# Adding the two halves of the attention output at the PSUM bank, and three reorderings in the mixer after it

### What is the reference?

```python
# attention: (4, 8, 1152, 64) -> queries pooled in pairs, 576 per head
q_pool = q.reshape(B, H, S // 2, 2, D).mean(axis=3)
attn = softmax(scale * q_pool @ k.T)
x = attn @ v                                   # to (4, 576, 512)
# mixer: d_ff 1024, the two halves are u and v
h = np.maximum(x @ w_in, 0.0)
u, v = h[..., :512], h[..., 512:]
v_n = (v - mean(v)) / sqrt(var(v) + 1e-6)
v_s = einsum('ts,bsd->btd', w_spatial, v_n) + b_spatial[None, :, None]
x = (u * v_s) @ w_out
# routing and experts: an expert for each token (the last one's is kept
# where the local gate is open), then p[e] * (relu(x @ w1[e]) @ w2[e])
```

### What does the change do?

In attention, ScalarE copies only the lower half of `acc` out, into the lower partitions of `out_t`; VectorE then reads the upper half from the bank and that copy, and writes their sum (`fold`), once for each of the four groups. `moved`, its DMAs and the two adds of a pair are gone; the bank is free after the fold. The stores wait for the folds. Of the rest of `w_in`, two of the four blocks that GpSimd subtracted at the end of attention go to VectorE.

In the mixer, the last token tile holds its 64 tokens twice instead of once and zeros. Thus the values of the last tile come out twice; the lower 64 partitions get the low part (`stack_values`), so that two matmuls take the place of three for that tile in `weigh_tokens`. The values of the next batch are split during the projection of the present one, `spread` and `rank` stand after two of the four gate blocks, and the routing tables are cleared earlier.

```diff
         def load_v(par, head):
             sp.dma_start(v_nat[par][:], v_d[head]).then_inc(v_loaded[par], 16)
-        def move(j, side):
-            first, last = ((0, T), (T, 2 * T))[side]
-            sp.wait_ge(s["acc_evac"], 4 * j + 2 * side + 3)
-            sp.dma_start(moved[:, first:last], out_t[DH:P, first:last]
-                         ).then_inc(s["b_moved" if side else "a_moved"], 16)
-
         def store_a(j):
-            sp.wait_ge(s["a_added"], j + 1)
+            sp.wait_ge(s["acc_evac"], 4 * j + 3)
             sp.dma_start(x_dram[j, 0], out_t[0:DH, 0:T]).then_inc(s["a_stored"], 16)
         def store_b(j):
-            sp.wait_ge(s["b_added"], j + 2)
+            sp.wait_ge(s["acc_evac"], 4 * j + 5)
             sp.dma_start(x_dram[j, 1, :, MAIN:T], out_t[0:DH, T:T + REM]).then_inc(s["b_stored"], 16)
             sp.dma_start(x_dram[j, 1, :, 0:MAIN], out_t[0:DH, T + REM:2 * T]).then_inc(s["b_stored"], 16)
...
             pair(j, True, True, True)
         pair(PAIRS - 2, True, False, True)
         pair(PAIRS - 1, True, False, False)
-        move(PAIRS - 1, 1)
         late(1)
-        store_a(PAIRS - 1)
         store_inverse(PAIRS - 1)
         store_b(PAIRS - 1)
         late(2)
...
             act.wait_ge(s["inverse_turned"], j + 2)
             nc.scalar.copy(inverse_t[:], misc[0:NT, 0:P]).then_inc(s["inverse_evac"], 1)
-        def acc_out(g, pair):
+        def low_out(g, pair):
             a, b = GROUPS[g][0:2]
-            if g in (0, 2):
-                stored, count = (("a_stored", 16), ("b_stored", 32))[g // 2]
-                act.wait_ge(s[stored], count * pair + 1)
             act.wait_ge(s["av_done"], 4 * pair + g + 1)
-            nc.scalar.copy(out_t[:, a:b], acc[:, 0:b - a]).then_inc(s["acc_evac"], 1)
+            nc.scalar.copy(out_t[DH:P, a:b], acc[DH:P, 0:b - a]).then_inc(s["acc_low"], 1)
         for m, bank in enumerate((misc, acc, ring[0])):
             prep_evac(0, 0, m, bank)
...
             tile = NT * j + n
             for g, pair, _ in group_steps(j, n, before, True):
-                acc_out(g, pair)
+                low_out(g, pair)
             if n == AHEAD:
                 fill(j)
             if n == 2 and before:
...
                 exp(tile + 2, (n + 2) % NT)
         def tail(j):
-            acc_out(2, j)
+            low_out(2, j)
             late()
             evac_inverse(j)
-            acc_out(3, j)
+            low_out(3, j)
         walk(act, step, tail)
...
             dve.wait_ge(s["inverse_turned"], j + 1)
             nc.vector.reciprocal(inverse[:], sums[:]).then_inc(s["inverse_ready"], 1)
-        def add_moved(j, side):
-
-            first, last = ((0, T), (T, 2 * T))[side]
-            dve.wait_ge(s["b_moved" if side else "a_moved"], 16 * (j + 1 + side))
-            nc.vector.tensor_tensor(out_t[0:DH, first:last], out_t[0:DH, first:last], moved[:, first:last],
-                                    ALU.add).then_inc(s["b_added" if side else "a_added"], 1)
+        def fold(g, pair):
+
+            a, b = GROUPS[g][0:2]
+            if g in (0, 2):
+                stored, count = (("a_stored", 16), ("b_stored", 32))[g // 2]
+                dve.wait_ge(s[stored], count * pair + 1)
+            dve.wait_ge(s["acc_low"], 4 * pair + g + 1)
+            nc.vector.tensor_tensor(out_t[0:DH, a:b], acc[0:DH, 0:b - a], out_t[DH:P, a:b], ALU.add
+                                    ).then_inc(s["acc_evac"], 1)
         def step(j, n, before, after):
             tile = NT * j + n
             cols = slice(n * P, (n + 1) * P)
+            for g, pair, _ in group_steps(j, n, before, True):
+                fold(g, pair)
             if n + 2 < NT or after:
                 less_scores(tile + 2, (n + 2) % NT)
             if n == 0 and before:
                 invert_sums(j - 1)
-                add_moved(j - 1, 0)
-            elif n == 4:
-                add_moved(j - 1, 1)
             elif n == 5:
                 take_sums(0, SHARED, j)
             elif n == 8:
...
                 nc.vector.tensor_tensor(
                     pt_l[:, 3 * c:3 * c + 3, cols], ring[c][:, 0:CK].rearrange("p (i r) -> p i r", i=3),
                     pt_h[:, 3 * c:3 * c + 3, cols].bitcast(F32), ALU.subtract).then_inc(s["low_done"], 1)
+            if n >= NT - 2 and not after:
+                late(n)
         def tail(j):
+            fold(2, j)
             invert_sums(j)
             late(0)
-            add_moved(j, 0)
             late(1)
-            add_moved(j, 1)
+            fold(3, j)
         walk(dve, step, tail)
...
         return small[half] if t % 2 == 0 else tall[half]
     MAIN = (QT - 1) * P
+
+    def tokens_of(part, t):
+
+        cols = part[:, :, t * P:(t + 1) * P]
+        return cols if t < QT - 1 else cols.rearrange("p k (i r) -> p k i r", i=2)
+
+    def tokens_from(t):
+
+        cols = x_part(t, 0)
+        return cols if t < QT - 1 else cols.unsqueeze(2).to_broadcast([P, KD, 2, REM])
     def sync_parts(sp):
         def load_x(b, t):
...
             if n == QT:
                 pool.wait_ge(att["win_hi"], KD)
                 pool.wait_ge(att["turned"], 3 * (9 * PAIRS - 9 + QT - 1))
-            k = n - QT
-            cols = slice(FH, DF)
-            nc.gpsimd.tensor_tensor(win_l[:, k, cols], win_raw[:, k, cols], win_h[:, k, cols].bitcast(F32),
-                                    ALU.subtract).then_inc(s["win_lo_v"], 1)
-            if n in (QT + 1, QT + 2):
-                normalise(0, n - QT - 1)
+            if n in (QT + 1, QT + 3):
+                normalise(0, (n - QT) // 2)
+            if n in (QT, QT + 3):
+                k = n - QT
+                cols = slice(FH, DF)
+                nc.gpsimd.tensor_tensor(win_l[:, k, cols], win_raw[:, k, cols], win_h[:, k, cols].bitcast(F32),
+                                        ALU.subtract).then_inc(s["win_lo_v"], 1)
         return normalise, late
...
             if t == 0 and isinstance(b, int) and b == 0:
                 pe.wait_ge(s["win_lo_v"], KD)
                 pe.wait_ge(att["neg_done"], 9 * PAIRS)
-            if t == QT - 1 and isinstance(b, int) and b == 0:
-                pe.wait_ge(s["zeroed"], 2)
             if t == 0 and not (isinstance(b, int) and b == 0):
                 pe.wait_ge(s["y_ready"], QT * (b - 1) + 1)
             pe.wait_ge(s["x_lo"], QT * b + t + 1)
...
             for t in range(QT):
                 v_tile(b, t)
-        def halves(out, terms):
-
+        def weigh_tokens(out, cols):
+
+            last = QT - 1
             for half in range(2):
-                cols = slice(half * HT, (half + 1) * HT)
-                mm = three(out[:, half, 0:HT], [(a, (bh[:, cols], bl[:, cols])) for a, (bh, bl) in terms])
+                tokens = slice(half * HT, (half + 1) * HT)
+                terms = [pair for t in range(last) for pair in (
+                    (val_h[:, t, cols], wsp_h[:, t, tokens]), (val_h[:, t, cols], wsp_l[:, t, tokens]),
+                    (val_l[:, t, cols], wsp_h[:, t, tokens]))]
+                terms += [(val_h[:, last, cols], wsp[:, last, tokens]) for wsp in (wsp_h, wsp_l)]
+                for i, (a, w) in enumerate(terms):
+                    mm = nc.tensor.matmul(out[:, half, 0:HT], a, w, start=(i == 0), stop=(i == len(terms) - 1))
             return mm
         def gate_half(b, m, half):
...
             if half == 1:
                 mm.then_inc(s["u_done"], 1)
-        def gates(b, start):
-            for m in range(start, KD):
+        def gates(b, ms):
+            for m in ms:
                 for half in range(2):
                     gate_half(b, m, half)
         def spatial(b, ms=range(KD)):
             for m in ms:
                 if m == 0:
-                    pe.wait_ge(s["val_lo"], b + 1)
+                    pe.wait_ge(s["val_stacked"], b + 1)
                 if m < 2:
                     pe.wait_ge(s["u_ready"], KD * (b + 1))
                 else:
                     pe.wait_ge(s["gated_ready"], KD * b + m - 1)
                 cols = slice(m * P, (m + 1) * P)
-                halves(wide[m % 2], [
-                    ((val_h[:, t, cols], val_l[:, t, cols]), (wsp_h[:, t], wsp_l[:, t]))
-                    for t in range(QT)]).then_inc(s["sp_done"], 1)
+                weigh_tokens(wide[m % 2], cols).then_inc(s["sp_done"], 1)
         def y_part(t, ks):
             cols = slice(t * P, (t + 1) * P)
...
             mm.then_inc(s["placed_done"], 1)
         values(0)
-        pe.wait_ge(s["zeroed"], ZEROED)
         pe.wait_ge(s["win_lo_u"], 1)
         pe.wait_ge(att["acc_evac"], 4 * PAIRS + 1)
...
         turn_wsp(KD)
         turn_wout()
         pe.wait_ge(s["wsp_lo"], QT)
+        pe.wait_ge(s["zeroed"], ZEROED)
         spatial(0, range(1))
         router_weights()
         spatial(0, range(1, KD - 1))
...
         def batch(b, more):
             values(b + 1)
             project(b)
-            gates(b + 1, 0)
+            gates(b + 1, range(2))
             spread(b)
```

(107 more changed lines are left out.)

### What did one profiled run look like?

The page is one execution under the profiler, slowest core; times in us unless marked ns, Lnnn a source line. Parts: engine busy times, 40 slices in busy tenths (PEclk is TensorE's granted clock), DMA queues, the critical chain, the costliest instruction groups (busy, mean ns, idle before and its releaser), DMA issues.

```text
span 1158.7 us, 23078 instructions
## 1 busy us (share of the span) xinstructions
PE 1067.9 (92%) x6937; PEld 977.5 (84%) x6938; DVE 726.1 (63%) x1268; ACT 597.0 (52%) x1184; POOL 584.9 (50%) x689
## 2 busy tenths in 40 slices
PE   5999999999999999999789999999839999899997
PEld 5999999999999999999679999999827887687885
DVE  3888888888888888888643273635626532733422
ACT  4777777777777777777342232324304322623211
POOL 5888888888988888987612102020213301411210
PEclk9999999999999999999888999999959999999999
DMA  5455444555443455542551112140247412530110
GB/s 191 149 173 163 139 127 123 153 157 172 151 145 114 125 163 165 167 132 75 125 144 46 37 38 86 36 159 1 78 144 266 157 36 66 210 127 28 36 46 23
DMA packets 94176, 135.43 MB, mean 117 GB/s; under 512 B 12654, under 2 KB 47742, under 8 KB 94144
## 3 DMA queue, kind: packets, MB, share of 16 engines
q1 hardware_dynamic: 64784, 62.49, 19.4%
q10 hardware_dynamic: 23376, 52.59, 14.3%
q0 software_dynamic: 5984, 19.95, 4.8%
HBM read 73.93 MB, written 57.40 MB: 113 GB/s over the span
## 4 chain that ended last, share of the span: by engine, by line
PE 67%; issue 10%; DVE 9%; POOL 7%; DMA 3%; ACT 2%; DVEq 2%; POOLq 0%; SPq 0%; ACTq 0%
PE scores L494 10%; PE second_ps L1764 10%; PE acc L519 9%; PE first_ps L1756 8%; PE ring L501 8%; PE wide L1001 7%; PE tall L1001 4%; PE smalls L1069 3%; PE tall L1069 3%; DVE pt_l L736 2%; DVE mid L733 1%; PE ht_ps L1748 1%; POOL pt_h L358 1%; POOL pt_l L361 1%; PE misc L461 1%
## 5 line engine op out<-in xcount | busy, mean ns | idle before, releaser
L682 DVE TENSOR_SCALAR_CACHE_REDUCE probs<-scores 128x1152 f32<-128x1152 f32 x144 | 194.9, 1354 | 92.6 <-PE scores L494 92.6
L501 PE MATMUL ring<-consts,probs 128*128 128x128 f32 x1296 | 183.3, 275 | 20.1 <-DVE pt_l L736 18.8
L494 PE MATMUL scores<-k_t,q_t 128*128 128x384 f32 x960 | 196.2, 342 | 3.6 <-DVE q_t L687 1.9
L599 ACT ACTIVATE probs<-probs,neg_max 128x1152 f32<-128x1152 f32 x144 | 180.8, 1256 | 0.4 <-DVE probs L682 0.3
L519 PE MATMUL acc<-pt_h,v_parts 128*128 128x256 f32 (+1 forms) x576 | 171.5, 319 | 8.3 <-POOL pt_l L361 7.7
L501 PEld LDWEIGHTS ring<-consts,probs 128*128 128x128 f32 x1296 | 149.5, 141 | 32.7 <-DVE pt_l L736 29.8
L494 PEld LDWEIGHTS scores<-k_t,q_t 128*128 128x128 f32 x960 | 165.5, 190 | 5.4 <-issue 2.3
L647 ACT CAST pt_h<-ring 128x384 fp32r<-128x384 f32 x288 | 137.2, 483 | 62.3 <-PE ring L501 59.5
L519 PE MATMUL acc<-pt_l,v_parts 128*128 128x256 f32 (+1 forms) x576 | 158.3, 296 | 0.0
L361 POOL TENSOR_TENSOR pt_l<-mid,pt_h 128x384 fp32r<-128x384 f32 x144 | 146.2, 1015 | 12.0
L736 DVE TENSOR_TENSOR pt_l<-ring,pt_h 128x384 fp32r<-128x384 f32 x288 | 145.2, 544 | 0.0
(11 more groups left out here) (237 smaller groups left out, 2396.7 us busy)
## 6 DMA issues: line engine op xcount, KB each, us to landing
sorted_tokens<-pad_row ACTq DMA_DIRECT2D x16, 2570.0 KB, 11.3
x_and_u<-moe_w POOLq DMA_DIRECT2D x10, 1024.0 KB, 6.3
k_nat<-k SPq DMA_DIRECT2D x32, 288.0 KB, 2.8
v_nat<-v SPq DMA_DIRECT2D x32, 288.0 KB, 4.6
q_nat<-q SPq DMA_DIRECT2D x32, 256.0 KB, 3.3
w_raw<-moe_w ACTq DMA_DIRECT2D x3, 2048.0 KB, 10.4
rows_in<-sorted_tokens SPq DMA_DIRECT2D x23, 257.0 KB, 2.7
moved<-out_t SPq DMA_DIRECT2D x32, 144.0 KB, 2.3
```

The lines of the kernel that those rows point to most:

```text
L494: mm = nc.tensor.matmul(scores[:, c, 0:CK], q_t[:, side, n + par], k_t[par][:, c * CK:(c + 1) * CK], start=(i == 0), stop=(i == len(terms) ...
L501: mm = nc.tensor.transpose(ring[c][:, i * P:(i + 1) * P], probs[n % 3][:, c, i * P:(i + 1) * P], ident)
L599: nc.scalar.activation(probs[n % 3][:], probs[n % 3][:], ACT.Exp, bias=neg_max[:, n % 3:n % 3 + 1], scale=-1.0, accum_out=row_sum[:, n:n + ...
L682: nc.vector.tensor_scalar(probs[n % 3][:], scores[:, :, 0:CK], -0.5 * DH ** -0.5, None, ALU.mult, ALU.min, accum_out=neg_max[:, n % 3:n % ...
```

### How long did it take before?

| | |
|---|---|
| time, median of 3 runs (lowest to highest) | 1162.63 us (1160.68 to 1165.55) |
| time of the profiled execution, and its span | 1160.34 us, 1158.7 us |
| TensorE busy | 1067.9 us, 92% of the span |
| VectorE busy | 726.1 us, 63% |
| ScalarE busy | 597.0 us, 52% |
| GpSimd busy | 584.9 us, 50% |
| 60 to 530 us, in attention (470 us): TensorE, VectorE, GpSimd busy | 450.25, 393.82, 404.55 us |
| chain that ended last, TensorE's share | 67% |

### Faster or slower?

Run time went down by 2.6%.

| | before | after |
|---|---|---|
| time, median (lowest to highest) | 1162.63 us (1160.68 to 1165.55) | 1132.05 us (1131.67 to 1133.09) |
| ratio, with its 95% interval | | 0.9736 (0.9702 to 0.9771) |
| profiled execution, its span | 1160.34 us, 1158.7 us | 1132.05 us, 1130.4 us |
| TensorE busy | 1067.9 us, 92% | 1064.8 us, 94% |
| VectorE busy | 726.1 us | 725.8 us |

A forecast was written before the change was run, and what follows sets the result against it. TensorE was taken to bound the kernel in both changed stages. The sum was 1162.6 + 5 (attention) - 12 (mixer), about 1156 us; with a little for the lighter VectorE queue, 1154 us, range 1136 to 1178.

The forecast's parts named there:

- The fold's waits: Attention: folds waiting for ScalarE's copy stall TensorE about 0.5 us at most folds, about 2 us per pair or 32 us.
- the sign of a term: Attention's net term: 0 to 12 us worse after the 18.8 us freed, taken as +5 us, so slower.
- VectorE's `pt_l`: Attention: almost all TensorE idle time is the transposes' wait for it, 18.8 us in 25 waits, up to all freed.
- two waits: Mixer: the gates' wait for the tables, 3.0 us, goes; the one for `x_parts`, 3.8 us, goes mostly.
- the wait for the routing tables: Mixer: the gates' wait for the tables, 3.0 us, goes, since nothing needs them so early.
- the wait for `x_parts`: Mixer: this 3.8 us wait goes mostly, as loads of tiles 2 and 3 no longer stand behind the last move.
- The saved matmuls: Mixer's spatial product: 28 matmuls instead of 30 per bank, 0.137 us each; 32 fewer save 4.4 us.
- Earlier splitting and ranking: Mixer: values split earlier and ranks moved under the gates remove about 2 us more.
- The way to the other side: Attention: folds delay `less_scores` over 1 us in all four steps per pair, 58 us of stalls, near 1185 us; slower 0.27.

### Why was the prediction wrong?

**The main cause.** The kernel is 30.6 us faster (1162.63 to 1132.05 us) mainly because TensorE waits less in attention's pairs and at the handover from attention to the mixer, and because, in the profiled execution, it no longer runs at half clock there. Both parts of the change bear on the handover, and their gains add up: with only the fold in attention the kernel gained 17.9 us, with only the mixer's part 12.6 us. By stage, in the profiled executions: 15.8 us come from the handover of attention to the mixer (last pair to the end of the first spatial product), 6.6 us from the other pairs, 3.5 us from the later batches, and 3.0 us from the start, by chance. The forecast was 8.6 us, so the direction was right and the size was not: the pairs account for some 12 us of the error and the handover for some 8.

**The fold's waits: mis-sized, and this turned the sign of a term.** A fold is VectorE's sum of the two halves of the output at the bank, four for a pair. The prediction said that a fold's wait for ScalarE's copy stalls TensorE by about 0.5 us at most folds, about 2 us for a pair or 32 us, and set attention at 5 us slower. The pairs became 6.6 us faster: 14 of them took 477.5 us before and 470.9 after, and in all the profiles 470.7 to 471.1 with the fold and 477.5 to 479.5 without. VectorE does wait for the copy, as the groups of VectorE show. Before (count, busy us, mean ns, then idle time before it and what ended it):

```profile
L682 DVE TENSOR_SCALAR_CACHE_REDUCE probs<-scores 128x1152 f32<-128x1152 f32 x144 | 194.9, 1354 | 92.6 <-PE scores L494 92.6
...
L712 DVE TENSOR_TENSOR out_t<-out_t,moved 64x576 f32<-64x576 f32 x33 | 41.6, 1261 | 1.5 <-DMA moved<-out_t 1.5
```

After:

```profile
L663 DVE TENSOR_SCALAR_CACHE_REDUCE probs<-scores 128x1152 f32<-128x1152 f32 x144 | 194.2, 1349 | 17.8 <-PE scores L481 13.8
...
L696 DVE TENSOR_TENSOR out_t<-acc,out_t 64x256 f32<-64x256 f32 (+1 forms) x64 | 28.8, 449 | 67.5 <-ACT out_t L602 67.4
```

The 64 folds wait 67.4 us for ScalarE's copy, about 1.1 us each. But VectorE waited for the scores at that very place before, 92.6 us ahead of `less_scores`, and only 17.8 us are left. The wait took the place of another one. The prediction laid the durations end to end and did not ask how long VectorE stood idle there anyway. It also put almost all of TensorE's idle time in attention down to VectorE's `pt_l`, 18.8 us, and left out 7.7 us of waits for GpSimd's part of it; after the change 1.2 and 0.7 us of the two are left. The price for TensorE is seen in its busy time over the same 13 pairs, before and then after (stretch, us, TensorE busy with its instructions, granted clock, DMA share, GB/s):

```profile
58.07:501.70 443.63, 424.49 (x3135) 1.00 0.50 146
```

```profile
55.07:492.32 437.25, 434.42 (x3133) 1.00 0.48 140
```

Idle time fell from 19.1 to 2.8 us, while busy time rose by 9.9 us for the same matmuls. Their ends are modelled, so short waits can hide in it. If all of the rise is put down to the folds, a pair saves 1.25 us and pays 0.76: an estimate of 12 us over 16 pairs where the prediction had 32.

**The handover was counted by two waits alone.** The prediction took 3.0 us for the wait for the routing tables and most of 3.8 us for the wait for `x_parts`, the split input of the mixer, as the list of waits had them. The first was right. Of the second only 1.7 us went in the whole change. With the fold alone it went altogether; 2.1 us are left where GpSimd is relieved and the last pair ends 2 us earlier. Two things were missing. First, GpSimd paced the last pair: before, TensorE waited 2.9 us there for GpSimd's part of `pt_l`, and with GpSimd's old share of `w_in` put back it waited 2.6 us and the pair took 33.1 us instead of 31.1; with the fold alone, GpSimd's share as before, it was again 2.6 and 33.1 us. Second, TensorE ran at half clock before. The windows of the trace before, from the last pair on, with the same columns:

```profile
535.60:566.50 30.90, 26.46 (x188) 1.00 0.56 139
566.50:573.40 6.90, 5.05 (x18) 0.51 0.04 10
573.40:580.20 6.80, 4.50 (x20) 1.00 0.84 211
580.20:587.00 6.80, 5.29 (x12) 0.50 0.48 124
...
614.40:621.20 6.80, 6.80 (x58) 1.00 0.34 95
621.20:628.00 6.80, 6.80 (x30) 0.50 0.21 59
```

and of the trace after:

```profile
526.00:557.10 31.10, 26.91 (x190) 1.00 0.55 129
557.10:574.60 17.50, 15.42 (x72) 1.00 0.68 185
...
600.00:606.80 6.80, 6.80 (x54) 1.00 0.23 66
```

Before, three stretches of 6.8 us have a granted clock of 0.50, 1.2 instead of 2.4 GHz. The first began within the wait of 2.9 us for GpSimd, the second within the wait of 3.8 us for `x_parts`, with TensorE busy for 26.46 of 30.90 us and for 4.50 of 6.80 us ahead of them; ahead of the third, in the first spatial product, it was busy throughout. After, there is none. What one costs is seen in 90 matmuls of the spatial product, which took 12.34 us in a later batch and, before, in the first batch, by the chain of waits:

```profile
622.79 14.43 PE wide L1001 x90
```

Over that whole stage, the five kernels with 28 matmuls to a bank agree: it takes 18.5 us with no such stretch, 20.1 us with 3.4 us of it and 21.6 us with 6.8 us. So one stretch of 6.8 us costs 3.1 us there, and the three at most about 9 us, of which nothing stands in the list of waits. The handover's 15.8 us then come out so, as an estimate: 4.7 us are the two waits, 2.1 us the shorter waits of the last pair (6.2 to 4.1 us), 1.1 us the saved matmuls of the first batch, and the 7.9 us left lie within the price of the half clock.

Outside the first spatial product the clock fell eight times in this part of the eight profiles, each time within a wait of 2.6 to 3.8 us or at most 1.4 us behind it. With the tables cleared late, it was behind a wait of 3.0 us; with the loads of x held back, behind one of 3.3 us. But the kernel before waited the same 3.0 us for its tables and kept its full clock. The stretch within the first spatial product is not explained: it came in the profiles of all six kernels tried, after stretches in which TensorE was mostly busy, and not in the profile of the changed kernel. The clock differs between executions of one kernel: with one thing of the changed kernel altered, in four kernels of four executions each, five of the sixteen had a mean granted clock of 0.984 or 0.985 and the others 0.978 to 0.983; the three of the changed kernel had 0.984, 0.984 and 0.982. So some 3 us of the measured gain, the price of this stretch, may be luck; whether the change removes it stays open.

**The saved matmuls: right.** The prediction gave 4.4 us for 32 matmuls saved in the spatial product. With the third product for the last token tile put back, a batch took 1.1 us longer, 4.3 us in four.

**Earlier splitting and ranking: too much.** The prediction gave about 2 us for splitting the next batch's values and ranking its tokens earlier. The three later batches became 3.5 us shorter, of which the matmuls are 3.2, so about 0.3 us is left: the waits for the split values and for VectorE's gating (1.6 and 1.1 us) went, but the first spatial product of each batch now waits 0.8 us for ScalarE's `u`, 2.3 us in all.

**The way to the other side** (every fold delays VectorE by over 1 us, three stalls of 1.2 us a pair, 1185 us) did not come about. The delay by over 1 us was there, and VectorE's idle time took it up. Its terms as given (58 us against 18.8 and 12) add up to 1190 us and not 1185.

### What carries over to other kernels?

An engine that gets a new wait pays only what exceeds the wait it already had at that place, so subtract its old idle time before you add the new one. Around a handover between stages, read the granted clock in windows beside the list of waits: with the tables cleared late, a wait of 3 us cost 1.6 us more behind it, and the list shows only the wait. An addition of two operands in SBUF that runs beside GpSimd can be moved to where one operand is still in PSUM.

### What did the runs show of the hardware?

**The slow add was a blocked one.** The old add lay beside GpSimd's split of the values, in the timeline before:

```profile
343.81 1.43 POOL L361 TENSOR_TENSOR v_parts<-v_nat,v_parts 128x576 fp32r<-128x576 f32 x1
```

GpSimd's instruction started at 343.81 and ended at 345.24; the add started at 343.82 and ended at 345.85, 0.61 us later. In pairs where the add came first it took 0.75 us and GpSimd's instruction 2.04. The durations (minimum, median, maximum, in ns) of the add before, and of the fold after:

```profile
L712 DVE TENSOR_TENSOR out_t<-out_t,moved x33: 744/1202/2049, 37.2 to 574.3; 64x576 f32<-64x576 f32 x33
```

```profile
L696 DVE TENSOR_TENSOR out_t<-acc,out_t x64: 416/450/484, 37.3 to 560.9; 64x256 f32<-64x256 f32 x32, 64x320 f32<-64x320 f32 x32
```

The fold, with one operand in PSUM, hardly varies. The Trainium skill, "SBUF — State Buffer", section "Who interferes with whom", states that a VectorE instruction with two SBUF inputs contends with a GpSimd instruction that reads SBUF, that the order of issue decides which of the two is blocked, and that a VectorE instruction with at most one SBUF input does not contend, outside the modes that use two ports. This trace agrees: 0.75 us for the add issued first, 2.03 us for the one issued just behind GpSimd's instruction, and 0.42 to 0.48 us for a fold.

**The clock at the start varies by chance.** The same scores early in the kernel, before and then after, by the timeline:

```profile
20.24 2.29 PE L494 MATMUL scores<-k_t,q_t 128*128 128x384 f32 x6 [0.85 <-DVE q_t L693]
```

```profile
19.17 1.34 PE L481 MATMUL scores<-k_t,q_t 128*128 128x384 f32 x6 [1.22 <-DVE q_t L674]
```

The work up to there is all but the same in both, yet TensorE came to its full clock at 23.8 us before and at 15.4 us after. In all eight profiles it came between 15.4 and 25.6 us, and the first stage took 55.1 to 58.3 us, 55.5 us with attention as before and the mixer changed. So 3 us of the profiled 28.3 are no merit of the change.
